# Attention and two mixing layers on one core: the probabilities of batches 2 to 7 turned through DRAM instead of on TensorE

### What is the reference?

```python
# q, k, v: (8, 8, 576, 64)
scores = scale * matmul(q_c, k_c^T)            # in chunks of 64 positions, scale = 1/8
attn = exp(scores - max(scores))
attn = attn / (sum(attn) + 1e-09)
x = matmul(attn, v_c)  -> (8, 576, 512)
# first layer
h = relu(x^T @ w_tok1) @ w_tok2                # 576 -> 256 -> 576 over positions
u = x + h^T
x = u + relu(u @ w_ch1) @ w_ch2                # 512 -> 1536 -> 512
# second layer
h = relu(x @ w_in); u, v = halves of h         # 512 -> 1024
v_s = w_spatial @ normalise(v) + b_spatial
out = (u * v_s) @ w_out
```

### What does the change do?

In batches 2 to 7 the four transposes of PT are gone. VectorE writes the probabilities of a tile in columns ordered by 32-column halves of the heads (`by_column`); SyncE stores the tile to DRAM (`prob_out`) and reads it back in four loads that move its 32 x 32 blocks to where they belong (`prob_in`); VectorE turns the blocks (`turn_p`) at fixed groups (`TURNS_P`). The subtraction of the maximum and the scaling become two instructions of half the width each, and the sum runs over two axes. Scores go two tiles ahead of the values: SC.0 and SC.1 stand together, then PV.0 with SC.2 and so on, and PV.3 with PV.4; SC.1 and PV.4 change halves of the banks for it (`region`). q and k have three buffers instead of two and are turned in place, at groups given by `TURNS`. A buffer is loaded again once the scores from it are done. SyncE's order of loads is new, with the stores and block loads of the probabilities in between. Batches 0 and 1 keep the old way for the probabilities.

```diff
--- before.py
+++ after.py
...
@@ -59,9 +60,13 @@
     NG = len(GROUPS)
 
 
-    PLAN = {1: "SC.0", 3: "PT.0", 6: "PV.0 SC.1", 8: "PT.1", 9: "PV.1 SC.2", 11: "PT.2",
-            12: "PV.2 SC.3", 14: "PT.3", 15: "PV.3 SC.4", 17: "PT.4", 18: "PV.4",
+    PLAN = {1: "SC.0 SC.1", 6: "PV.0 SC.2", 9: "PV.1 SC.3", 12: "PV.2 SC.4", 17: "PV.3 PV.4",
             19: "M.0", 20: "M.1", 21: "UA.0 UA.1", 22: "UA.2 UA.3"}
+
+    TURNS_0 = {22: (2, 1)}
+    TURNS = {5: (1, 2), 8: (1, 3), 11: (1, 4), 18: (2, 0), 19: (2, 1)}
+
+    TURNS_P = {6: 0, 9: 1, 12: 2, 16: 3, 17: 4}
 
     REST_0 = {1: "UB.0 UB.1", 2: "UB.2 UB.3"}
     PLAN_0 = {4: "SC.0", 6: "PT.0", 7: "PV.0 SC.1", 9: "PT.1", 10: "PV.1 SC.2", 12: "PT.2", 13: "PV.2 SC.3", 15: "PT.3",
@@ -77,6 +82,10 @@
         if j < B - 1:
             return side + jobs(j + 1, (PLAN if j > 0 else PLAN_0).get(g, ""))
         return side + jobs(0, SPATIAL.get(g, ""))
+
+    def moved(b):
+
+        return b >= 2
 
     def scores_first(side):
         return [job for job in side if job[0] == "SC"] + [job for job in side if job[0] != "SC"]
@@ -117,11 +126,29 @@
     for job in SEQ:
         if job[0] in TWO_PART:
             parts[job] = len(parts) + 1
-    in_bank = {n: [job for job in SEQ if n in BANKS[job]] for n in range(8)}
-
-    def beside(b, t):
-
-        return b > 0 and 0 <= t < KS
+
+    def halves(job):
+
+        kind, b, t = job
+        own = "sv"
+        if b > 0 and kind == "SC":
+            own = "v" if moved(b) and t == 1 else "s"
+        if b > 0 and kind == "PV":
+            own = "s" if moved(b) and t == KS else "v"
+        return [(n, half) for n in BANKS[job] for half in own]
+
+    in_half = {(n, half): [job for job in SEQ if (n, half) in halves(job)] for n in range(8) for half in "sv"}
+
+    full_no, with_scores, last_values = dict(number), {}, {}
+    for j in range(B):
+        for g in range(NG):
+            pieces = [job for job in behind(j, g) if job[0] in ("SC", "PV")]
+            for job in pieces:
+                full_no[job] = number[pieces[-1]]
+            values = [job for job in pieces if job[0] == "PV"]
+            for job in values:
+                with_scores[job] = [other for other in pieces if other[0] == "SC"]
+                last_values[job] = values[-1]
 
     def tile_no(b, t):
         return b * NT + t
@@ -164,12 +191,12 @@
 
         ZONE_A = 69632
         zone_a = zone(ZONE_A)
-        qn, at = place("qn", [P, 2, PAIRS * P], F32, zone_a)
-        kn, at = place("kn", [P, 2, PAIRS * P], F32, at)
+        qn, at = place("qn", [P, 3, PAIRS * P], F32, zone_a)
+        q_t, _ = place("q_t", [P, PAIRS, P], F32, at - PAIRS * P * 4)
+        kn, at = place("kn", [P, 3, PAIRS * P], F32, at)
+        k_t, _ = place("k_t", [P, PAIRS, P], F32, at - PAIRS * P * 4)
         vn, at = place("vn", [P, 2, PAIRS, 2, D], F32, at)
-        q_t, at = place("q_t", [P, PAIRS, P], F32, at)
-        k_t, at = place("k_t", [P, PAIRS, P], F32, at)
-        prob, at = place("prob", [P, 2, PAIRS, 2, CHUNK], F32, at)
+        prob, at = place("prob", [P, 2, C], F32, at)
         p_t, at = place("p_t", [P, PAIRS, P], F32, at)
         xh, at = place("xh", [P, KS, C], F32R, at)
         xl, at = place("xl", [P, KS, C], F32R, at)
@@ -271,6 +298,12 @@
             return side[:, :, :] if a == 0 else acc[:, a - 4:a - 2, :]
 
         SCORES, VALUES = slice(0, 256), slice(256, 512)
+
+        def region(job):
+            kind, b, t = job
+            if kind == "SC":
+                return VALUES if moved(b) and t == 1 else SCORES
+            return SCORES if moved(b) and t == KS else VALUES
 
         X2_PIECES = 2 * KC + 1
 
...
@@ -338,6 +373,8 @@
         out_ready = sem("out_ready")
         out_stored = [sem(f"out_stored{s}") for s in range(2)]
 
+        p_dram = nc.dram_tensor("p_scratch", (2, P, C), F32, kind="Internal").ap()
+
         W_FIRST = [(t1h[:, :, :], t1l_raw[:, :, :], t1l[:, :, :]), (t1rem_h[:, :], t1rem_raw[:, :], t1rem_l[:, :]),
                    (t2h[:, :, :], t2l_raw[:, :, :], t2l[:, :, :])]
         WL_TOK = len(W_FIRST)
...
@@ -379,16 +413,38 @@
             return b == 0 and t % 2 == 1
 
         def q_tile(b, t):
+            if b > 0:
+                return blocks(qn, b, t).rearrange("p (g s) -> p g s", g=PAIRS)
             return q_t_odd if odd(b, t) else q_t
 
         def k_tile(b, t):
+            if b > 0:
+                return blocks(kn, b, t).rearrange("p (g s) -> p g s", g=PAIRS)
             return k_t_odd if odd(b, t) else k_t
 
+        def parity(b, t):
+            return tile_no(b, t) % 2
+
         def p_tile(b, t):
+            if moved(b) and t == KS:
+                return prob[:, 1 - parity(b, t), :].rearrange("p (g s) -> p g s", g=PAIRS)
             return p_t_odd if odd(b, t) else p_t
 
+        def passed(b, t):
+
+            return (tile_no(b, t) - 2 * NT) // 2 + 1
+
         def prob_tile(b, t):
-            return prob[0:rows(t), tile_no(b, t) % 2, :, :, :]
+            return prob[0:rows(t), tile_no(b, t) % 2, :]
+
+        def by_head(b, t):
+            return prob_tile(b, t).rearrange("p (g e k) -> p g e k", e=2, k=CHUNK)
+
+        def by_column(b, t):
+            return prob_tile(b, t).rearrange("p (e h g c) -> p e h g c", e=2, h=2, c=BLK)
+
+        def by_block(b, t):
+            return prob[:, tile_no(b, t) % 2, :].rearrange("p (q x) -> p q x", x=P)[:, 0:rows(t) // BLK, :]
 
         def v_tile(b, t):
             return v_pro[:, t, :, :, :] if b == 0 else vn[:, later(b, t) % 2, :, :, :]
@@ -400,7 +456,12 @@
             return v_tile(b, t)[h2 * CHUNK:(h2 + 1) * CHUNK, :, a, :], src[h2, :, :, :]
 
         def blocks(buf, b, t):
-            return buf[:, later(b, t) % 2, 0:PAIRS * rows(t)]
+            return buf[:, later(b, t) % 3, 0:PAIRS * rows(t)]
+
+        def scored(b, t):
+
+            n = later(b, t) - 3
+            return ("SC", 0, KS) if n < 0 else ("SC", 1 + n // NT, n % NT)
 
         def block_of(buf, src, b, t, z, g):
 
@@ -471,15 +532,27 @@
 
             def load_q(b, t):
                 if later(b, t) >= 2:
-
-                    sp.wait_ge(q_t_ready, NT + later(b, t) - 1)
-
+                    sp.wait_ge(side_full, number[scored(b, t)])
                 load_blocks(qn, q_in, b, t, q_loaded, range(4) if (b, t) == (1, 0) else range(1))
 
-            def load_k(b, t):
+            def load_k(b, t, quarters=range(4)):
                 if later(b, t) >= 2:
-                    sp.wait_ge(k_t_ready, NT + later(b, t) - 1)
-                load_blocks(kn, k_in, b, t, k_loaded)
+                    sp.wait_ge(side_full, number[scored(b, t)])
+                load_blocks(kn, k_in, b, t, k_loaded, quarters)
+
+            def prob_out(b, t):
+                par = parity(b, t)
+                sp.wait_ge(prob_ready, tile_no(b, t) + 1)
+                sp.dma_start(p_dram[par, 0:rows(t), :], prob_tile(b, t)
+                             ).then_inc(p_stored[par], DMA)
+
+            def prob_in(b, t):
+                par, n = parity(b, t), rows(t)
+                sp.wait_ge(p_stored[par], DMA * passed(b, t))
+                for z in range(P // BLK):
+                    sp.dma_start(by_block(b, t)[z * BLK:(z + 1) * BLK, :, :],
+                                 p_dram[par, 0:n, z * P:(z + 1) * P].rearrange("(q r) x -> r q x", r=BLK)
+                                 ).then_inc(p_loaded[par], DMA)
 
             def load_first(text):
                 for x, t in (job.split(".") for job in text.split()):
@@ -519,18 +592,43 @@
                                      x2[j % 2][:, :, at_:at_ + s1 - s0]).then_inc(x2_stored, DMA)
 
 
-            for j in range(B - 1):
+            for t in range(3, NT):
+                load_k(1, t)
+                load_q(1, t)
+            for t in range(3):
+                load_k(2, t)
+                load_q(2, t)
+            for j in range(1, B - 1):
                 b = j + 1
                 more = b + 1 < B
-                if j > 0:
-                    store_x2(j - 1)
-                load_k(b, 3)
+                load_k(b, 3, range(2))
+                store_x2(j - 1)
+                prob_out(b, 0)
+                load_k(b, 3, range(2, 4))
+                prob_out(b, 1)
+                prob_in(b, 0)
                 load_q(b, 3)
+                prob_in(b, 1)
                 load_k(b, 4)
+                prob_out(b, 2)
                 load_q(b, 4)
-                for t in range(3) if more else ():
-                    load_k(b + 1, t)
-                    load_q(b + 1, t)
+                prob_in(b, 2)
+                if more:
+                    load_k(b + 1, 0)
+                prob_out(b, 3)
+                if more:
+                    load_q(b + 1, 0)
+                prob_in(b, 3)
+                if more:
+                    load_k(b + 1, 1, range(2))
+                prob_out(b, 4)
+                if more:
+                    load_k(b + 1, 1, range(2, 4))
+                    load_q(b + 1, 1)
```

(117 more changed lines are left out.)

### What did one profiled run look like?

How to read it: one execution, slowest core, us unless ns; L and a number is a source line. 1 busy time by engine, 2 the same in 40 slices (tenths; PEclk the granted TensorE clock), 3 DMA queues, 4 the chain that set the end, 5 groups by cost and what they waited for, 6 DMA issues and landing times.

```text
span 1252.5 us, 20722 instructions
## 1 busy us (share of the span) xinstructions
PE 1235.2 (99%) x8385; PEld 1060.0 (85%) x8385; DVE 522.5 (42%) x1079; ACT 332.7 (27%) x647; POOL 190.0 (15%) x217
## 2 busy tenths in 40 slices
PE   6999999999999999999999999999999999999998
PEld 5878888888888888888888888889988998998997
DVE  5354344453353353453352222154633552562551
ACT  4442122121122121121121121124332442432322
POOL 4571111111111111111110141021000000000000
PEclk9999999999999999999999999999999999999999
DMA  9563123123222222232210231030210211111001
GB/s 227 120 125 61 49 45 58 49 49 54 52 48 50 52 52 47 52 55 44 53 31 1 72 115 34 1 110 1 77 72 5 77 42 34 45 66 42 1 9 68
DMA packets 191167, 70.34 MB, mean 56 GB/s; under 512 B 165664, under 2 KB 175520, under 8 KB 191072
## 3 DMA queue, kind: packets, MB, share of 16 engines
q1 hardware_dynamic: 133088, 53.55, 16.6%
q10 hardware_dynamic: 53376, 6.02, 3.4%
q0 software_dynamic: 4608, 9.45, 3.1%
HBM read 50.05 MB, written 18.87 MB: 55 GB/s over the span
## 4 chain that ended last, share of the span: by engine, by line
PE 97%; DMA 1%; DVE 1%; SPq 0%; ACT 0%; POOL 0%; ACTq 0%; issue 0%
PE acc L1220 24%; PE hid L1205 24%; PE acc L1078 15%; PE hid L1078 9%; PE side L1078 9%; PE side L1087 3%; PE side L1120 2%; PE side L1106 2%; PE side L1164 2%; PE side L1148 1%; PE side L1113 1%; PE side L1153 1%; DMA k_pro<-in_k 1%; PE hid L1087 1%; PE side L1116 0%; DMA qn<-in_q 0%
## 5 line engine op out<-in xcount | busy, mean ns | idle before, releaser
L881 DVE SCALAR_TENSOR_TENSOR hidl<-hid,hidh 128x512 fp32r<-128x512 f32 x108 | 74.5, 690 | 256.9 <-ACT hidh L698 256.9
L1220 PE MATMUL acc<-hidh,w2h 128*128 128x512 f32 x432 | 173.7, 402 | 0.0
L1220 PE MATMUL acc<-hidh,w2l 128*128 128x512 f32 x432 | 168.9, 391 | 0.0
L1220 PE MATMUL acc<-hidl,w2h 128*128 128x512 f32 x432 | 168.5, 390 | 0.0
L698 ACT ACTIVATE hidh<-hid 128x512 fp32r<-128x512 f32 x108 | 64.6, 598 | 295.9 <-PE hid L1205 289.2
L595 POOL DMA_DIRECT2D vn<-in_v x126 | 76.8, 617 | 331.3 <-PE side L1164 311.5
L1220 PEld LDWEIGHTS acc<-hidh,w2l 128*128 128x128 f32 x432 | 81.1, 188 | 17.8
L1205 PE MATMUL hid<-uh_a,w1h 128*128 128x512 f32 x240 | 95.8, 399 | 0.0
L1220 PEld LDWEIGHTS acc<-hidh,w2h 128*128 128x128 f32 x432 | 81.1, 188 | 16.8
L1220 PEld LDWEIGHTS acc<-hidl,w2h 128*128 128x128 f32 x432 | 81.2, 188 | 15.2
L1205 PE MATMUL hid<-uh_a,w1l 128*128 128x512 f32 x240 | 93.7, 391 | 0.0
(11 more groups left out here) (292 smaller groups left out, 2715.9 us busy)
## 6 DMA issues: line engine op xcount, KB each, us to landing
x2l_raw<-x_scratch SPq DMA_DIRECT2D x32, 256.0 KB, 5.0
out<-out_tile SPq DMA_DIRECT2D x32, 256.0 KB, 2.0
vn<-in_v POOLq DMA_DIRECT2D x126, 64.0 KB, 2.5
kn<-in_k SPq DMA_DIRECT2D x448, 16.0 KB, 1.9
qn<-in_q ACTq DMA_DIRECT2D x324, 16.0 KB, 2.0
w1l_raw<-in_moe_w_ch SPq DMA_DIRECT2D x6, 512.0 KB, 5.5
w2l_raw<-in_moe_w_ch SPq DMA_DIRECT2D x6, 512.0 KB, 7.0
x_scratch<-x_a SPq DMA_DIRECT2D x2, 1024.0 KB, 4.8
```

What stands on the lines that cost most here:

```text
L881: return nc.vector.scalar_tensor_tensor(lo, src, 0.0, hi.bitcast(F32), op0=ALU.max, op1=ALU.subtract)
L1220: last = nc.tensor.matmul(acc[:, c, :], w, x, start=(f == 0 and e == 0), stop=(f == KF - 1 and e == len(ops) - 1))
```

### How long did it take before?

| | |
|---|---|
| median of three executions | 1253.04 us (1252.24 to 1254.1) |
| the profiled execution, its span | 1252.5 us |
| TensorE matmul busy (PE) | 1235.2 us, 99% |
| VectorE busy (DVE) | 522.5 us, 42% |
| ScalarE busy (ACT) | 332.7 us, 27% |
| GpSimd busy (POOL) | 190.0 us, 15% |
| TensorE's share of the chain of waits | 97% |
| of it, probability turns, line 1153 | 2% (of the chain from 420 to 520 us: 2.6%) |
| a block load of k or q: issue to landing | 1.9 us, 2.0 us |
| a VectorE transpose of 128x512 | 0.70 us |

### Did it help?

The edit cost 1.5% of the run time.

| | before | after |
|---|---|---|
| median of four executions | 1253.57 us (1252.24 to 1255.80) | 1272.30 us (1269.34 to 1276.34) |
| ratio | | 1.0152, 95% interval 1.0133 to 1.0171 |
| profiled execution, its span | 1252.5 us | 1271.6 us |
| mean granted clock of TensorE | 1.000 | 0.988 |
| TensorE matmul busy | 1235.2 us | 1229.0 us |

The account below looks back on a forecast made before the run. The prediction took TensorE to bound the kernel. Savings of 15.9 and 2.3 us, 18.2 in all, gave 1234.8 us; with 3 us of waiting for tile 4 it forecast 1237.5 us, range 1233.5 to 1246.

Parts of the forecast that it names:

- TensorE bounds the kernel, and only its instructions count unless the new path makes it wait: Whole kernel: TensorE is 97% of the chain of waits and runs without a gap where attention stands beside the channel product.
- The gain of 18.2 us: TensorE, batches 2 to 7: removed probability turns save 15.9 us, fewer places for scores and values 2.3, giving 1234.8.
- the two parts of the gain: On TensorE: 15.9 us from 30 removed turns, 2.3 us from scores and values leaving its stream in five places, not six.
- Tiles 0 to 3 have time in hand, VectorE's added work is off the path: Most tiles have 10 us or more in hand; about 1.2 us of added VectorE work per tile is off the path.
- The last tile is late by 0 to 1.5 us per batch, 3 us in all: Tile 4, batches 2 to 6: ready at 56 us, wanted at about 55; 0 to 1.5 us waiting each, 3 in all.
- The hope that issues for the 64-row tile would be shorter: SyncE's queue: at 64 rows some issues should take less than the 0.47 us each counted for 59 issues.
- The way to a slower kernel that the prediction named: DRAM trip late for every tile: 0.8 us of waiting in each of 30, 24 us, ending at 1258.
- The chance of 0.05 for slower: Whole kernel: chance 0.05 of being slower by over 0.2%, against 0.92 for faster by over 0.2%.

### Why was the prediction wrong?

**The main cause.** The change took some 18 us of work from TensorE and lost some 39 us again, all at one place in five batches. The probabilities of the last, 64-row tile came back late from DRAM, because SyncE issued their store and loads behind block loads of the next batch's q and k. TensorE stood 4.1 to 6.4 us each time, 26.5 us in all, and then ran at about half its clock for a few microseconds, which cost 11.7 us more (12.4, when the values of this tile are counted as they run without a wait, 0.46 us instead of 0.61). With SyncE's order of issues alone changed (of 20 block loads of the next batch's second tile that stood ahead of the late loads, 16 moved behind them) the kernel took 1235.2 us, against 1272.3 with the change as it stands and 1253.6 before it.

**TensorE bounds the kernel, and only its instructions count unless the new path makes it wait: right, as far as it went.** After the change TensorE's share of the chain is 95%, where it was 97%, and a new share of 2%, in which the chain names no releaser, is its standing in front of the last tile's values.

**The gain of 18.2 us (15.9 for 30 turns at 0.49 or 0.69, 2.3 for one entry less into small matmuls per batch), to 1234.8: right.** With the waits gone the kernel took 1235.22 us. Each of the six stages then took 2.97 to 2.99 us less than before the change, 17.9 in all, where the prediction had 3.03. The small difference is a misreading: it charged the turn of the 64-row tile 0.44 us, the time of a turn of 128 rows, and its own row in the trace of before is this:

```profile
477.50 0.39 PE side L1153 x4
```

With 0.39 the price of that turn is 0.64 us, and with the turn put back on TensorE each stage was indeed 0.63 to 0.64 us longer; that kernel took 1238.81. The profiled spans differ by 19.0 us (1252.5 and 1233.5), and the 1.0 beyond the 17.9 lies ahead of the stage of batch 2, where this change of work has no part. No run took the two parts of the gain apart.

**Tiles 0 to 3 have time in hand, VectorE's added work is off the path: right.** With only the last tile turned on TensorE again, the kernel took 1238.8 us, and each stage was longer by that turn alone. VectorE's added work was 0.7 us per tile and not about 1.2 (busy 522.5 us before, 543.5 after), which changed nothing. In the change as it stands VectorE waited for the last tile's load five times, 44.2 us in all and up to 10.0 at once, in the middle of its in-order stream, and TensorE paid only for the tile itself.

**The last tile is late by 0 to 1.5 us per batch, 3 us in all: this step failed.** The prediction had named the way: the last tile's loads stand 59 issues behind the third tile's probabilities on SyncE's queue. Its term was mis-sized, 26.5 us of standing where 3 were counted, and the clock behind the standing, 11.7 us, was not in the sum at all. Where the numbers went, in the stage of batch 5, counted from its first scores at 435.12 us:

- The start was nearly right. The third tile's probabilities were ready at 25.7 us, about 26 in the prediction, and its store was issued at 26.7.
- 59 issues at 0.47 us were to take 28 us. They took 30.0 (461.78 to 491.79), 0.51 each. In the kernel before, 16 had taken 7.49 us; here 16 such loads took 8.36. The hope that issues for the 64-row tile would be shorter had no row behind it, and 4 of them took 1.85 us, as the others did.
- So the last load was issued at 56.7 us instead of 54, the tile had landed and was turned at 59.0 instead of 56, and TensorE wanted it at 54.9, about 55 in the prediction. By the prediction's own numbers, 56 against 55, there was no slack for an estimate that was 3 us short.
- The batches differ. In batch 2 TensorE wanted the tile at 53.5 us, since other side work was shorter, and the queue was already 3 us behind at the third tile (probabilities ready at about 169.5 us, store at 172.5): wait 5.75 us. In batch 6 it wanted the tile at 56.5 us, but the third tile's scores came later too, and the wait was 4.54 us. The prediction had one deadline for all stages.

**The clock was left out.** This is the line of the stretch behind the first wait (us, busy of each engine, granted clock, DMA share, GB/s):

```profile
204.50:210.90 6.40, 6.35 (x29) 5.16 (x30) 4.39 (x7) 1.06 (x2) 2.45 (x4) 0.53 0.51 92
```

TensorE is busy throughout at a granted clock of 0.53, the lower of its two levels (1.2 and 2.4 GHz) for nearly all of the stretch; before, it had stood for 5.75 us. The work that takes 0.61 + 2.95 us at the full clock took 1.12 + 5.23. The Trainium skill, page "TensorE: Matmul & The Clock Gate", section "Part 1: The HAM clock gate", says that a gate passes half or all of the clock's pulses by how busy the engine has lately been. The trace agrees: the granted clock was 1.00 from 145.26 to 198.18 us, where TensorE worked without a gap, and 0.53 behind the 5.75 us of standing. That the standing is the cause, and not only in company with it, is shown by filling it: with 34 useless matmuls (4.25 us) in each wait, the profiled execution kept a clock of 1.000, ran the values and the group behind them at the full rate all five times, and was 9.0 us shorter than the one with bare waits (spans 1262.6 and 1271.6), although it did 21 us more work. Not every execution gained as much: of four, the times ran from 1263.5 at a clock of 0.999 to 1274.4 at 0.991. What separates them isn't settled.

**The way to a slower kernel that the prediction named** was a trip through DRAM too late for every one of 30 tiles, at 1258 us. The kernel got slower by one tile in each of five batches. The chance of 0.05 for slower was far too small: in the prediction's own sum the tile came after its deadline, and what a larger miss would cost was never compared with the gain.

**What the issuing costs.** The Trainium skill, page "DMA: Bandwidth & Descriptors", section "Anatomy of one DMA — SWDGE (gpsimd) path", says that a wait for a semaphore (a counter by which one engine waits for another) happens on the issuing engine before dispatch. The trace agrees: SyncE's queue stood in six waits for finished probabilities, 12.7 us in all. But in the stretch that decided the time, from 461.78 to 491.79 us, it did not wait at all. It was held by its own issues: the last tile's probabilities were ready at 479.65 us and their store was issued at 482.54, 2.9 us later, when 8 block loads ahead of it had been issued. The same page's section "Issuing engines are not separate DMA queues" calls the time to start a DMA usually small beside the DMA. Here one issue took 0.51 us of an in-order queue and a load landed in 1.9 to 2.1 us, so one issue is about a quarter of one load; but 59 issues in a row took 30.0 us, and they outweigh the 2 us of landing.

### What carries over to other kernels?

Work moved from the bound engine to a path of store, load and turn is worth its price on that engine only if each piece has a deadline with slack: list for every piece when it is wanted, and count the issues that stand ahead of it in the in-order queue, each at its measured time on that queue while it is full, in the stage with the shortest work as well as in a middle one. A wait in a chain that was gapless costs more than its length when the clock falls behind it, here 11.7 us on top of 26.5. Before such a change is given up, look at the order of the queue: moving 16 of 20 block loads behind the late ones turned 1272.3 us into 1235.2.

### What was not expected of the hardware?

- Behind a stand of 4.1 to 6.4 us TensorE began at about half its rate in five cases of five: 16 small matmuls in 1.12 instead of 0.61 us, the next 12 large ones in 3.91 to 5.34 instead of 2.95. With the stand filled for 4.25 us and up to 2.60 us of it left, all of them ran at the full rate in the profiled execution.
- Issues of 16 KB block loads on SyncE's queue took from 0.45 to 0.72 us each on average: in the stage of batch 5 groups of eight took 3.63 to 5.73 us. Why some groups take longer stays open.
